# Twelve-pass attention and gated-layer pipeline: steady passes without a loop, fillers regrouped, more 32-column tiles

## The diff under test

It does the following.

- The hardware loop over passes 2 to 9 becomes a Python loop: the eight passes are written out on every engine but the one that issues the loads.
- `OUT_PARTS` goes from 4 to 6: twelve parts of two products instead of eight of three. Two of them stand before turn 2, one after each later pair of turns, two after level 0, two after level 1 and one after level 2. The `busy` products follow the same places: two at each of twelve `out` steps instead of eight.
- The steps `angle`, `phase`, `own` and `route` move by about one level, the square of the finished rows becomes a step of its own, and outputs of a chunk stand in pairs between gate steps.
- The product of the queries with the chunk's own decay, which VectorE did on the transposed tiles at the start of a pass (96x1024, two a pass), is done by GpSimd on the queries before they are rotated and transposed (128x384, two a pass). The wait of level 0 on it goes.
- The products of `output` (64 columns of weights), `state` (96) and `logits` (128) are cut into tiles of 32 columns of weights: twice as many products in `output`, three instead of one for each head in `state`, four instead of one in `logits`.

```diff
-OUT_PARTS = 4
+OUT_PARTS = 6
 STEPS = [
-    ... ("lev", "turn", 0), ("lev", "turn", 1), ("fin", "out", 0),
+    ... ("lev", "turn", 0), ("lev", "turn", 1), ("fin", "out", 0), ("fin", "out", 1),
...
-    ("lev", "level", 0), ("fin", "out", 6),
-    ("wts", "split", 0), ("lev", "level", 1), ("pre", "double", 0), ("pre", "double", 1), ("fin", "out", 7),
-    ("wts", "split", 1), ("lev", "level", 2), ("glu", "gate", 0),
-    ("wts", "split", 2), ("lev", "level", 3), ("fin", "route", 0), ("glu", "gate", 1),
-    ("wts", "split", 3), ("lev", "level", 4), ("glu", "gate", 2),
-    ("wts", "split", 4), ("lev", "level", 5), ("pre", "angle", 0), ("glu", "gate", 3),
-    ("wts", "split", 5), ("lev", "level", 6), ("pre", "angle", 1), ("pre", "phase", 0), ("pre", "own", 0), ("glu", "gate", 4),
-    ("lev", "turn_back", 0), ("pre", "rotate", 0), ("pre", "phase", 1), ("pre", "own", 1), ("glu", "gate", 5), ("fin", "logits", 0),
+    ("lev", "level", 0), ("fin", "out", 7), ("fin", "out", 8),
+    ("wts", "split", 0), ("lev", "level", 1), ("pre", "double", 0), ("pre", "double", 1), ("fin", "out", 9), ("fin", "out", 10),
+    ("wts", "split", 1), ("lev", "level", 2), ("fin", "out", 11), ("fin", "square", 1), ("glu", "gate", 0),
+    ("wts", "split", 2), ("lev", "level", 3), ("pre", "angle", 0), ("glu", "gate", 1),
+    ("wts", "split", 3), ("lev", "level", 4), ("fin", "route", 0), ("pre", "angle", 1), ("glu", "gate", 2),
+    ("wts", "split", 4), ("lev", "level", 5), ("pre", "phase", 0), ("glu", "gate", 3),
+    ("wts", "split", 5), ("lev", "level", 6), ("pre", "phase", 1), ("pre", "own", 0), ("glu", "gate", 4),
+    ("lev", "turn_back", 0), ("pre", "rotate", 0), ("pre", "own", 1), ("glu", "gate", 5), ("fin", "logits", 0),
...
-                with eng.Fori(2, NP - 2) as i:
+                for i in range(2, NP - 2):
                     body(i, ("sq", "pre", "lev", "glu", "fin"))
...
# GpSimd, step own
                                 g.tensor_tensor(qk[u][:, :, :], q_t[u][:, :, :], k_t[u][:, :, :], ALU.mult).then_inc(sm["qk_ready"], 1)
+                                pool.wait_ge(sm["qk_ready"], np_ + u + 1)
+                                pool.wait_ge(sm["r_ready"], np_ + u + 1)
+                                g.tensor_tensor(q_t[u][:, :, :], q_t[u][:, :, :], r_[u][:, :, :], ALU.mult).then_inc(sm["qr_ready"], 1)
# VectorE, step first
                                     dve.wait_ge(sm["evac_done"], i * TA + CREDIT + turns_until(u) - 2)
-                                    w.tensor_tensor(QT[u][:, :, :], QT[u][:, :, :], RT[u][:, :, :], ALU.mult).then_inc(q_level[u], 1)
-
# TensorE, output
-                                    for half_no in range(2):
-                                        at = slice(half_no * HALF, (half_no + 1) * HALF)
+                                    for j in range(NBLOCK):
+                                        at = slice(j * BLOCK, (j + 1) * BLOCK)
                                         mm.matmul(pM[at, h * D:(h + 1) * D], A[u][:, h, at], v_t[u][:, h, :], start=True, stop=False)
...
# TensorE, state
-                                    ins = mm.matmul(pM[0:D2, h * D:(h + 1) * D], KTM[u][:, h, :], v_t[u][:, h, :], start=True, stop=True)
+                                    for j in range(D2 // BLOCK):
+                                        at = slice(j * BLOCK, (j + 1) * BLOCK)
+                                        ins = mm.matmul(pM[at, h * D:(h + 1) * D], KTM[u][:, h, at], v_t[u][:, h, :], start=True, stop=True)
# TensorE, logits
-                                        ins = mm.matmul(pO[:, s_ * NE:(s_ + 1) * NE], x2T[:, kk, s_ * P:(s_ + 1) * P], enT[:, kk, :],
-                                                        start=(kk == 0), stop=(kk == KC - 1))
+                                        for j in range(NBLOCK):
+                                            at = slice(j * BLOCK, (j + 1) * BLOCK)
+                                            ins = mm.matmul(pO[at, s_ * NE:(s_ + 1) * NE], x2T[:, kk, s_ * P + j * BLOCK:s_ * P + (j + 1) * BLOCK],
+                                                            enT[:, kk, :], start=(kk == 0), stop=(kk == KC - 1))
```

More of the change, by code:

```diff
@@ L78 @@
 BUSY_TURNS, BUSY_LEVELS, BUSY_END = 2, 3, 1
-OUT_PARTS = 4
+OUT_PARTS = 6
 STEPS = [
[L83 to L88, removed]
-    ("pre", "tangent", 0), ("pre", "tangent", 1),
-    ("lev", "level", 0), ("fin", "out", 6),
-    ("wts", "split", 0), ("lev", "level", 1), ("pre", "double", 0), ("pre", "double", 1), ("fin", "out", 7),
-    ("wts", "split", 1), ("lev", "level", 2), ("glu", "gate", 0),
-    ("wts", "split", 2), ("lev", "level", 3), ("fin", "route", 0), ("glu", "gate", 1),
-    ("wts", "split", 3), ("lev", "level", 4), ("glu", "gate", 2),
-    ("wts", "split", 4), ("lev", "level", 5), ("pre", "angle", 0), ("glu", "gate", 3),
-    ("wts", "split", 5), ("lev", "level", 6), ("pre", "angle", 1), ("pre", "phase", 0), ("pre", "own", 0), ("glu", "gate", 4),
-    ("lev", "turn_back", 0), ("pre", "rotate", 0), ("pre", "phase", 1), ("pre", "own", 1), ("glu", "gate", 5), ("fin", "logits", 0),
@@ new lines @@
+    ("glu", "norm", 0), ("pre", "roots", 0), ("pre", "roots", 1), ("lev", "turn", 0), ("lev", "turn", 1), ("fin", "out", 0), ("fin", "out", 1),
+    ("lev", "turn", 2), ("lev", "turn", 3), ("pre", "sums", 0), ("pre", "sums", 1), ("fin", "out", 2),
+    ("lev", "turn", 4), ("lev", "turn", 5), ("glu", "scale", 0), ("pre", "recip", 0), ("lev", "first", 0), ("fin", "out", 3),
+    ("lev", "turn", 6), ("lev", "turn", 7), ("pre", "recip", 1), ("fin", "out", 4),
+    ("lev", "turn", 8), ("lev", "turn", 9), ("pre", "quotients", 0), ("fin", "out", 5),
@@ new lines @@
+    ("lev", "turn", 10), ("lev", "turn", 11), ("lev", "first", 1), ("pre", "quotients", 1), ("fin", "out", 6), ("glu", "turn_in", 0), ("fin", "square", 0),
+    ("pre", "tangent", 0), ("pre", "tangent", 1),
+    ("lev", "level", 0), ("fin", "out", 7), ("fin", "out", 8),
+    ("wts", "split", 0), ("lev", "level", 1), ("pre", "double", 0), ("pre", "double", 1), ("fin", "out", 9), ("fin", "out", 10),
+    ("wts", "split", 1), ("lev", "level", 2), ("fin", "out", 11), ("fin", "square", 1), ("glu", "gate", 0),
@@ L98 @@
     ("lev", "turn_back", 1), ("pre", "rotate", 1), ("glu", "gate", 6),
-    ("lev", "output", 0), ("glu", "gate", 7), ("lev", "output", 1), ("glu", "gate", 8),
-    ("lev", "state", 0), ("glu", "gate", 9), ("sq", "squares", 0), ("sq", "squares", 1),
-    ("lev", "output", 2), ("glu", "gate", 10), ("sq", "abs", 0), ("sq", "abs", 1), ("lev", "output", 3), ("glu", "gate", 11),
+    ("lev", "output", 0), ("lev", "output", 1), ("glu", "gate", 7),
+    ("lev", "state", 0), ("glu", "gate", 8), ("sq", "squares", 0), ("sq", "squares", 1), ("glu", "gate", 9),
@@ L102 @@
+    ("lev", "output", 2), ("lev", "output", 3), ("glu", "gate", 10), ("sq", "abs", 0), ("sq", "abs", 1), ("glu", "gate", 11),
     ("lev", "state", 1),
@@ L213, in build @@
                      "signed_ready dd_ready rd_ready ima_ready rmd_ready t_ready r_ready rr_ready absre_ready at_ready th_ready "
-                     "thp_ready nr_ready thr_ready carry_ready abs_ready sc_ready q_rotated qk_ready diag_ready own_ready "
+                     "thp_ready nr_ready thr_ready carry_ready abs_ready sc_ready q_rotated qk_ready qr_ready diag_ready own_ready "
                      "kcs_ready tp_ready evac_done y_ready kv_ready x_ready decayed_ready state_ready "
@@ L324, in _ @@
                     pool.sem_inc(sm["tp_ready"], TA)
-                    for each in (sm["thr_ready"], sm["state_ready"], sm["carry_ready"], sm["x_ready"], sm["h_ready"], sm["lg_copied"], sm["x2_ready"], *a_copied, *a_high, *k_level):
+                    for each in (sm["thr_ready"], sm["state_ready"], sm["carry_ready"], sm["x_ready"], sm["h_ready"], sm["lg_copied"], sm["x2_ready"], *a_copied, *a_high, *k_level, *q_level):
                         pool.sem_inc(each, ONE)
@@ L400, in body @@
                                 pool.wait_ge(sm["diag_ready"], np_ + u + 1)
+                                pool.wait_ge(sm["qr_ready"], np_ + u + 1)
                                 pool.wait_ge(sm["tp_ready"], i * TA + TA + turns_until(u))
@@ L520, in body @@
                                     qr, kl = halves(QT[u], L, 1), halves(KT[u], L, 0)
-                                    dve.wait_ge(q_level[u], i * (LEVELS + 1) + ell + 1)
+                                    dve.wait_ge(q_level[u], i * LEVELS + ell + ONE)
                                     w.tensor_tensor(qr, qr, pv[:, :, 0:1].to_broadcast([D2, H * nb, L]), ALU.mult).then_inc(q_level[u], 1)
@@ L715, in body @@
                                 act.dma_start(xd[bass.ds((e * U + s_) * P, P), 0:HD], x2[s_][:, :]).then_inc(x2_stored[s_], 16)
+                            elif step == "square":
+                                s_ = x
                                 s.activation(silu[:, 0:HD], x2[s_][:, :], ACT.Square, accum_out=ssq2[:, bass.ds(e * U + s_, 1)]).then_inc(sm["ssq2_ready"], 1)
```

(4 more changed lines are left out.)

## What the kernel has to compute

```python
# 1. attention with a complex decay for each step and feature
mag = sqrt(a_re**2 + a_im**2); scale = minimum(mag, 0.999) / (mag + 1e-6)
a = (a_re + 1j * a_im) * scale
for t in range(768):
    S = a[t][:, None] * S + outer(k[t], v[t])      # 48 x 48 for each batch and head
    y[t] = q[t] @ real(S)
# 2. gated layer with RMS norm, 384 -> 1536 -> 384
xn = y / sqrt(mean(y*y) + 1e-6) * rms_g
x = (silu(xn @ w_gate) * (xn @ w_val)) @ w_out
# 3. one of 8 experts for each token, 384 -> 1024 -> 384
logits = unit(x) @ unit(expert_emb).T / tau
out = gate * (relu(x @ w1[e]) @ w2[e])
```

## The kernel as it stood

| | |
|---|---|
| time, median of 3 runs (lowest, highest) | 1362.82 us (1362.58, 1363.04) |
| profiled execution: its own time, its span | 1365.36 us, 1363.6 us |
| mean granted TensorE clock of the span | 0.967 |
| PE (TensorE matmul) busy | 1242.6 us, 91%, 17313 records |
| DVE (VectorE) busy | 813.3 us, 60% |
| ACT (ScalarE) busy | 602.1 us, 44% |
| POOL (GpSimd) busy | 355.9 us, 26% |
| DMA | 57 GB/s over the span |

### One profiled run, no edit

The page is one execution under the profiler, slowest core; times in us unless marked ns, Lnnn a source line. Parts: engine busy times, 40 slices in busy tenths (PEclk is TensorE's granted clock), DMA queues, the critical chain, the costliest instruction groups (busy, mean ns, idle before and its releaser), DMA issues. The chain is left out here.

```text
span 1363.6 us, 42035 instructions
## 1 busy us (share of the span) xinstructions
PE 1242.6 (91%) x17313; PEld 1084.4 (80%) x17313; DVE 813.3 (60%) x1573; ACT 602.1 (44%) x1293; POOL 355.9 (26%) x337
## 2 busy tenths in 40 slices
PE   1678999899999999999999999999997899999996
PEld 0456888879687787968778797879786899999996
DVE  4887758485675838576584948545115455555553
ACT  3546354444545444554554455444313233344442
POOL 7505041232323032232303223200002222222221
PEclk9889899999999999999999999999997999999998
DMA  7132011111101011110201110000003633433311
GB/s 197 25 118 54 8 37 37 37 37 31 37 20 42 21 37 37 31 38 19 44 19 37 38 30 20 8 15 8 13 7 100 232 131 137 136 125 130 130 41 28
DMA packets 151824, 78.13 MB, mean 57 GB/s; under 512 B 130715, under 2 KB 144571, under 8 KB 151664
## 3 DMA queue, kind: packets, MB, share of 16 engines
q1 hardware_dynamic: 143264, 59.04, 16.2%
q0 software_dynamic: 4384, 11.88, 2.9%
q10 hardware_dynamic: 4016, 4.73, 1.0%
HBM read 66.15 MB, written 11.06 MB: 57 GB/s over the span
## 5 line engine op out<-in xcount | busy, mean ns | idle before, releaser
L881 PE MATMUL pO<-wo_sb,hid 128*128 128x384 f32 x576 | 210.8, 507 | 2.1 <-ACT x L713 1.2
L570 DVE TENSOR_TENSOR hid<-silu,pGV 128x256 f32<-128x256 f32 x144 | 60.2, 419 | 185.2 <-ACT silu L709 184.3
L709 ACT ACTIVATE silu<-pGV 128x256 f32<-128x256 f32 x144 | 55.2, 383 | 244.9 <-PE pGV L869 243.3
L881 PEld LDWEIGHTS pO<-wo_sb,hid 128*128 128x128 f32 x576 | 107.0, 198 | 61.7 <-issue 7.8
L867 PE MATMUL pGV<-xT_hi,wg_hi 128*128 128x256 f32 x432 | 139.0, 322 | 0.0
L1190 ACT ACTIVATE h_hi<-pH 128x256 fp32r<-128x256 f32 x128 | 49.0, 384 | 166.5 <-PE pH L1135 166.5
L869 PE MATMUL pGV<-xT_hi,wg_lo 128*128 128x256 f32 x432 | 121.7, 282 | 0.0
L867 PE MATMUL pGV<-xT_hi,wv_hi 128*128 128x256 f32 x432 | 121.6, 281 | 0.0
L868 PE MATMUL pGV<-xT_lo,wv_hi 128*128 128x256 f32 x432 | 121.6, 281 | 0.0
L868 PE MATMUL pGV<-xT_lo,wg_hi 128*128 128x256 f32 x432 | 121.4, 281 | 0.0
L869 PE MATMUL pGV<-xT_hi,wv_lo 128*128 128x256 f32 x432 | 121.2, 280 | 0.0
(11 more groups left out here) (213 smaller groups left out, 3184.0 us busy)
## 6 DMA issues: line engine op xcount, KB each, us to landing
w_sb<-in_moe_w SPq DMA_DIRECT2D x18, 1536.0 KB, 10.4
re<-in_a_re SPq DMA_DIRECT2D x24, 192.0 KB, 2.9
im<-in_a_im SPq DMA_DIRECT2D x24, 192.0 KB, 3.7
qin<-in_q SPq DMA_DIRECT2D x24, 192.0 KB, 2.8
kin<-in_k SPq DMA_DIRECT2D x24, 192.0 KB, 3.2
vin<-in_v SPq DMA_DIRECT2D x24, 192.0 KB, 2.6
routed_rows<-x ACTq DMA_DIRECT2D x24, 192.0 KB, 2.0
wo_sb<-in_moe_w_out SPq DMA_DIRECT2D x1, 2304.0 KB, 10.0
```

Source lines behind the costliest of these rows:

```text
L570: w.tensor_tensor(hid[:, f, :], act_g[f % 2], pGV[f % 2][:, TOKS:2 * TOKS], ALU.mult).then_inc(sm["h_ready"], 1)
L881: ins = mm.matmul(pO[:, 0:HD], hid[:, f, s_ * P:(s_ + 1) * P], wo_sb[:, f, :], start=(f == 0), stop=(f == NF - 1))
```

## On the chip

The kernel now needs 4.2% less time.

The changed kernel takes 1305.12 us (median of 4 runs, 1303.45 to 1307.95), beside 1362.93 us for the kernel before on the same chip: a ratio of 0.9576, with a 95% interval of 0.9557 to 0.9594, or 57.8 us less.

The account below looks back on a forecast made before the run. TensorE was taken to bound the twelve passes. 1363 us less 27 (loop), 15 (levels) and 21 (tiles), plus 5 (fillers), is 1305; with some level gain coming back, 1308 us, 1290 to 1332 in 8 cases of 10.

Parts of the forecast that it names:

- The loop: Where the loop turns back, seven times: TensorE's gaps (15 us) and the slow clock behind them (12 us) go, 27 us less.
- The levels: TensorE's waits between levels and before the phase product: moved filler and two products off VectorE save 15 us over ten passes.
- The extra fillers in passes 0 and 1: Eight more busy products of about 0.65 us in each of passes 0 and 1 cost some 5 us.
- The tiles: Output, state and logits products in 32-column tiles, 11 to 15 ns each: about 1.8 us a pass, 21 us over twelve.
- GpSimd: Its two new products, about 1 us each, lie on an engine 26% busy and should delay nothing.
- The rival, that written-out passes starve TensorE of instructions: Eight written-out passes: stalls with slow clock some three times a pass, about 1395 us; chance of slower 0.05.

## Afterwards

### Why the forecast met the time, and what in it was wrong

The forecast was 1308 us from a sum of 1305; measured were 1305.12. That the total came out so close is luck: the gain of order and decay was put 20 us too low, that of the tiles 19 us too high, that of the loop 8 us too high, and a cost of 5 us for extra fillers did not come. TensorE does bound the passes, as said, being busy for 733.4 of 777.5 us in ten passes before (a pass takes 75 to 80 us, not the 67 that the forecast names), and the main causes of the gain are two. Written out alone, the eight passes gave 19 us (1362.3 to 1343.0 us). The regrouped order together with the decay on GpSimd gave another 35 us (to 1307.5 us, with the products still wide). The small tiles gave the last 2.4 us, less than the runs scatter. These shares hold for this order of steps alone: the loop costs 19 us in the old kernel and 35 in the changed one, and the tiles are worth some 21 us in the old order.

**The loop: 27 us forecast, right in mechanism, a little high.** The sum took seven gaps of about 2.2 us where the loop turns back and seven stretches at half clock behind them. With the passes written out alone both went (idle and busy time of ten passes fell by 11.8 and 11.6 us) and 19.3 us were won. New gaps before the levels' products and one stretch at half clock gave some 4 us back, and pass 0 took 1.8 us longer. Undone in the changed kernel the loop cost 35 us, since there its gaps are 3.3 to 3.8 us long. The forecast left open what TensorE waits for at these gaps. Each ended 1.6 to 1.8 us after a 16 KB packet of the instruction queue had landed, 14 of 14 times: it is the next block of instructions.

**The levels: "1.5 us in each of ten passes, 15 us", much too small.** The step counted only TensorE's waits between the levels and before the phase product. Measured, the order and the decay together brought 35 us. A steady pass fell from 74.9 to 72.65 us: 1.2 us of it is idle time, and nearly all of the rest lies in the groups of the levels' products, which took 11.8 us a pass and then 10.8. Two passes that had long gaps before lost 4 us on top, and pass 0, pass 1 and the stretch from pass 11 on lost 6.0, 3.5 and 3.7 us (38 us in all in the profiled executions). The forecast also took order and decay as one and the same relief. With the passes written out and the products wide, the new order alone lowered the ratio from 0.986 to 0.975, the decay on GpSimd alone left it at 0.988, and both made it 0.961. The trace shows why the pair is needed. The new order ends the wait before the phase product (13.2 to 0.6 us), but alone it lengthens the wait for VectorE before level 1's second chunk from 0.86 to 1.34 us, with half clock behind it in five passes; the decay on GpSimd brings this wait to 0.32 us, and the half clock goes. In the old order the decay does not shorten it (0.97 us), and the issue waits of the ten passes grow from 3.3 to 11.2 us. Why the old order gains nothing there stays open.

**The extra fillers in passes 0 and 1: 5 us of cost forecast, none came.** With wide products and the decay on GpSimd, the new order with its eight more filler products made pass 1 0.3 us longer (71.6 to 71.9) and pass 0 3.5 us shorter (81.2 to 77.7). In pass 1 TensorE's busy time rose by 3.9 us and its idle time fell from 5.9 to 2.3: the fillers stood in time that was idle anyway. What shortened pass 1 was the decay on GpSimd: it alone took it from 75.4 to 71.6 us, as a stretch of 10 us at half clock went.

**The tiles: 21 us forecast, 2.4 measured and not clear of the scatter.** This is the step that failed outright. The rate it assumed, 11 to 15 ns a record, was about right: the 64 records of an output part took 0.83 to 0.92 us up to the next start, the logits' 48 took 0.52 and the state's 48 took 0.81, 17 ns each. By its own rates the sum came to 1.8 to 3.1 us a pass before the logits, so that its 1.8 was the low end; by the groups, logits included, it is 2.7 us in the old order and 2.2 in the new. In the old order, with the decay on GpSimd, that was won in full: the ten passes fell from 762.2 to 735.4 us. In the new order PE's busy time in ten passes fell by 12.1 us and its idle time rose by the same 12.1 us. Issue waits grew from 0.9 to 11.3 us, waits for VectorE's `hid` from 1.0 to 6.1, and three stretches at half clock behind the longer gaps, of 3.4 us each, kept some 5 us of the busy time. So what failed is the assumption that time saved on TensorE is time saved in the pass: it held beside a kernel with nearly the same issue waits (13.6 us with small tiles, 11.2 with wide ones, in the old order), and not beside one that has almost none. That shorter products bring TensorE sooner to the end of a block of instructions, and sooner to a product of VectorE that isn't ready, is the reading of these waits.

**GpSimd: said to delay nothing, and nothing contradicts it.** The two products a pass cost 10 us of its time (355.9 to 366.4 us), and in the ten passes TensorE waits for no product of GpSimd. Moving them back to VectorE made the kernel with wide products slower by 1.4% of the time before (ratio 0.975 against 0.961).

**The rival, that written-out passes starve TensorE of instructions: it came, in small.** The forecast gave it three gaps a pass and 1395 us; there were one or two long ones in six of the ten passes. They are waits for instructions. With 256 dead instructions put ahead of TensorE's program the gaps stayed at the same record of the same group in nine passes, with 128 they moved to another group. And over all kernels the 81 gaps of more than 0.5 us away from the ends of a loop each ended 1.2 to 1.6 us after a 16 KB packet of the instruction queue had landed. The Trainium skill's page Advanced Engine Details and Errata, section ISA Cache, states blocks of that size; what a late block costs is only in these traces, 0.6 to 1.7 us in the changed kernel.

### What to carry to other kernels

In this kernel the loop over a long body cost TensorE a gap of 2.0 to 3.8 us at each turn back and 3.4 to 6.9 us at half clock behind it; written out, most of that was won. Written-out code in turn had gaps of its own wherever a block of instructions came late, so before splitting products look whether the time saved is still there in a window of whole passes, busy and idle apart. And test parts in pairs, in both directions. An order of work and the load of a second engine were worth about 34 us together, and about 15 us and less than nothing alone; the same smaller tiles gave some 21 us in one order of work and 2 in another.

### What the runs showed of the hardware

- A gap of TensorE that nothing in the profile's waits ends can be the supply of instructions. All 95 such gaps of more than 0.5 us from pass 1 to the levels of pass 11, in eleven traces, ended 1.2 to 1.8 us after a 16 KB packet of the instruction queue had landed, the 14 at the ends of a loop among them. Their place stayed when 256 instructions were put ahead and moved when 128 were.
- Behind a gap of 1.67 us TensorE's granted clock fell from 2.4 to 1.2 GHz, a level of 0.50 in the windows above, though it had been at work for nearly 200 us before with no gap over 0.81 us. Behind gaps of 1.0 us it fell in some passes and not in others of the same kernel.
- 128 instructions that only wait for what has long happened put off TensorE's first product from 7.8 to 19.0 us, 256 of them to 33.0 us, that is 87 to 98 ns each.
- Tiles of 32 columns of weights with 48 moving columns took 0.83 to 0.92 us for the 64 records of an output part, against 1.06 us for its 32 records of 64 columns: half the width is 13 to 22% less time for the group, not half. The Trainium skill's TensorE: Matmul & The Clock Gate, section Part 3: Packing small matmuls — row/col tiling, says that such tiles run at once in the array. This trace fits with it, as twice the records take less time, but the gain over tiles of 64 columns is small.
